# Windowed mix and ELU MLP on one core: prologue with the first mix through PSUM, weight splits moved, blocks 0 and 1 transposed by TensorE

### What does this kernel compute?

```python
w = weight_gen - np.max(weight_gen, axis=-1, keepdims=True)
w = np.exp(w)
w = w / (np.sum(w, axis=-1, keepdims=True) + 1e-09)
x_pad = np.concatenate([np.zeros((B, pad, D), dtype=np.float32), x], axis=1)
idx = np.arange(S)[:, None] + np.arange(K)[None, :]
x_unf = x_pad[:, idx, :].reshape(B, S, K, H, group)
out = np.einsum('bshk,bskhg->bshg', w, x_unf)
...
h = x @ w_in
g = np.where(h > 0.0, h, alpha * (np.exp(np.minimum(h, 0.0)) - 1.0))
return (g @ w_out).astype(np.float32)
```

### Which lines change?

- The softmax weights of blocks 0 and 1 are made together, by VectorE and ScalarE. The table of ScalarE is loaded by an instruction of its own, and ScalarE issues six of block 0's eight halo loads.
- The weights are loaded in four parts each, behind block 0's x.
- Block 0's mix is shared two tiles to two. VectorE keeps its softmax weights, four of seven products and the running sum in PSUM.
- ScalarE writes the high half of five weight parts a second time into free PSUM banks (`mirror`), where VectorE reads it to make the low half. The other seven low halves are made by GpSimd, between the steps of block 1's mix; their high halves by ScalarE between the chunks of block 0.
- Block 0's first three chunks are computed in two halves of 256 tokens.
- Block 1 is transposed by TensorE too, in two steps behind chunks 13 and 14 of block 0; from block 2 on VectorE transposes as before, one chunk later.

The diff, cut to its core:

```diff
+    X_AFTER = (13, 14)
...
+    def ring(b):
+        steps = []
+        for f in range(CHUNKS):
+            steps.append(("h", f))
+            if not b.has_previous and f in X_AFTER:
+                steps.append(("x", X_AFTER.index(f)))
+        return steps
...
+        WIN_PARTS = [slice(a, a + d_ff // 4) for a in range(0, d_ff, d_ff // 4)]
...
+        SPLIT_AT = {1: ("out", 1), 2: ("in", 2), 3: ("rest", 2), 5: ("out", 2), 6: ("in", 3), 7: ("rest", 3),
+                    9: ("out", 3)}
+        HI_ORDER = [("in", 0), ("rest", 0), ("in", 1), ("rest", 1), ("out", 0)] + [SPLIT_AT[i] for i in sorted(SPLIT_AT)]
+        LO_ORDER = HI_ORDER[:5]
+        PLO_ORDER = HI_ORDER[5:]
...
-            return (4, 9) if b.has_previous else (6, 11)
+            return (6, 11) if b.first else (5, 10)
...
-        VECTOR_TILES = 3
-        VMIX = 6
+        VECTOR_TILES = 2
+        VMIX = 8
+        BANK_TAPS = 4
...
+        def reach_back(eng, n, at):
+            before = halo - n * TILES
+            for lo, hi in REACH_PARTS:
+                eng.dma_start(xwin[at + lo:at + hi, n, 0:before, :],
+                              x_v[at + lo - 1:at + hi - 1, RUN - before:RUN, :]).then_inc(s_reach[n], 16)
...
+            for n in range(2):
+                sp.dma_start(wg[:, n, :], wg_v[:, n * TILES:(n + 1) * TILES, :]).then_inc(s_wg[n], 16)
...
+            sp.wait_ge(s_zero, 1)
+            reach_back(sp, 0, 0)
+            sp.wait_ge(s_x[0], 16)
...
+            load_win(0)
+            load_win(1)
+            load_wout(0)
             sp.dma_start(xwin[:, 1, halo - TILES:, :], x_v[:, 0:2 * TILES, :]).then_inc(s_x[1], 16)
-            reach_back(1)
-            wout_v = w_out.rearrange("(f p) d -> p f d", p=P)
-            for a, part in enumerate(WOUT_PARTS):
-                sp.dma_start(wout_raw[:, part, :], wout_v[:, part, :]).then_inc(s_wout[a], 16)
+            sp.wait_ge(s_zero, 2)
+            for at in range(0, P, parts_per_batch):
+                reach_back(sp, 1, at)
+            load_wout(1)
...
+                if not b.first:
+                    sp.wait_ge(s_turned, b.count(1, -1))
...
+            zero, one_, two_ = Block(0, 0), Block(0, 1), Block(1, 0)
+            pool.wait_ge(s_vsoft, 2 * SOFTMAX)
+            nc.gpsimd.tensor_tensor(rows(probs[:, 0, :])[:, VECTOR_TILES * heads:, :],
+                                    rows(probs[:, 0, :])[:, VECTOR_TILES * heads:, :],
+                                    spread(first_rec[:, 0:ROWS], kernel)[:, VECTOR_TILES * heads:, :],
+                                    ALU.mult).then_inc(s_psoft, 1)
+            pool.wait_ge(s_psoft, 5)
+            pool.wait_ge(s_x[0], 16)
+            pool.wait_ge(s_reach[0], 16 * batch * len(REACH_PARTS))
+            products(0, VECTOR_TILES, TILES)
+            pair_sums(zero, VECTOR_TILES)
+            last_sums(zero, VECTOR_TILES)
+            nc.gpsimd.tensor_tensor(rows(probs[:, 1, :]), rows(probs[:, 1, :]), spread(first_rec[:, ROWS:], kernel),
+                                    ALU.mult).then_inc(s_psoft, 1)
+            pool.wait_ge(s_psoft, 6)
+            pool.wait_ge(s_x[1], 16)
+            pool.wait_ge(s_reach[1], 16 * batch * len(REACH_PARTS))
+            pool.wait_ge(s_vmix, VMIX)
+            pool.wait_ge(s_add, ADDS)
+            products(1, 0, TILES // 2, last=False)
+            products(1, TILES // 2, TILES)
+            low_half("out", 1)
+            low_half("in", 2)
+            low_half("rest", 2)
+            pair_sums(one_)
+            shifted(two_)
+            low_half("out", 2)
+            low_half("in", 3)
+            low_half("rest", 3)
+            last_sums(one_)
+            guarded(two_)
+            low_half("out", 3)
+            def body(b):
+                q = b.parity
+                if b is not two_:
+                    shifted(b)
+                    guarded(b)
+                scaled(b, wrec[:])
+                if b is not two_:
+                    low_parts(b.count(1, -2), 1 - q)
+                pool.wait_ge(s_psoft, b.count(SOFTMAX, 3))
+                pool.wait_ge(s_x[q], b.per_parity(16, 16))
+                pool.wait_ge(s_add, b.count(ADDS))
+                products(q, 0, TILES)
+                pair_sums(b)
+                last_sums(b)
+            body(two_)
+            body(Block(1, 1))
...
+            nc.scalar.preload_act_table(ACT.Exp)
+            act.wait_ge(s_zero, 1)
+            for at in range(parts_per_batch, P, parts_per_batch):
+                reach_back(act, 0, at)
+            def hi_half(kind, a):
+                hi, _, raw = split_of(kind, a)
+                if kind == "out":
+                    act.wait_ge(s_wout[a], 16)
+                else:
+                    act.wait_ge(s_win[a], 48)
+                nc.scalar.activation(hi, raw, ACT.Copy).then_inc(s_whi, 1)
+            def mirror(kind, a, banks):
+                _, _, raw = split_of(kind, a)
+                if kind == "out":
+                    raw = raw.rearrange("p (a f) d -> p a f d", a=2)
+                nc.scalar.activation(banks.bitcast(F32R), raw, ACT.Copy).then_inc(s_mirror, 1)
+            act.wait_ge(s_psoft, 2)
+            nc.scalar.activation(probs[:], probs[:], ACT.Exp).then_inc(s_esoft, 2)
+            for kind, bank in (("in", slot[2][:]), ("rest", slot[3][:])):
+                hi_half(kind, 0)
+                mirror(kind, 0, bank)
+            hi_half("in", 1)
+            hi_half("rest", 1)
+            act.wait_ge(s_vmix, VMIX)
+            mirror("in", 1, acc[0])
+            hi_of_pair(0, 0, 0, 1)
+            mirror("rest", 1, acc[1])
+            hi_half("out", 0)
+            mirror("out", 0, wout_banks())
+            hi_of_pair(0, 1, 1, 2)
...
+                for pos, (kind, i) in enumerate(ring(b)):
+                    s = slot_of(b, pos)
+                    if kind == "h":
+                        act.wait_ge(s_filled, ring_count(b, pos))
+                        ge(act, s_g, b.count(CHUNKS, i - 1))
+                        nc.scalar.activation(em[:, i % 2, :], slot[s][:], ACT.Exp).then_inc(s_exp, 1)
+                    else:
+                        hi_of_pair(1 - q, i, s, ring_count(b, pos))
...
+                    if not b.has_previous and kind == "h" and i in SPLIT_AT:
+                        hi_half(*SPLIT_AT[i])
...
+            both = wg[:].rearrange("p q (r k) -> p (q r) k", k=kernel)
+            both_probs = probs[:].rearrange("p q (r k) -> p (q r) k", k=kernel)
+            def spread(t, k):
+                return t.unsqueeze(2).broadcast_to([P, t.shape[1], k])
+            for q in range(2):
+                dve.wait_ge(s_wg[q], 16)
+            nc.vector.tensor_reduce(first_max[:], both, AX.X, ALU.max).then_inc(s_vsoft, 2)
+            dve.wait_ge(s_vsoft, 2)
+            nc.vector.tensor_tensor(both_probs, both, spread(first_max[:], kernel), ALU.subtract).then_inc(s_psoft, 2)
+            dve.wait_ge(s_esoft, 2)
+            nc.vector.tensor_reduce(first_sum[:], both_probs, AX.X, ALU.add).then_inc(s_vsoft, 2)
+            dve.wait_ge(s_vsoft, 4)
+            nc.vector.tensor_scalar_add(first_sum[:], first_sum[:], EPS).then_inc(s_psoft, 2)
+            dve.wait_ge(s_psoft, 4)
+            nc.vector.reciprocal(first_rec[:], first_sum[:]).then_inc(s_vsoft, 2)
+            n_rows = VECTOR_TILES * heads
+            end = VECTOR_TILES * d_model
+            banks = acc_all[:].rearrange("p (k n) -> p k n", n=BANK)[:, :, 0:end]
+            dve.wait_ge(s_vsoft, 6)
+            nc.vector.tensor_tensor(slot[1][:, 0:n_rows * kernel].rearrange("p (r k) -> p r k", k=kernel),
+                                    both_probs[:, 0:n_rows, :], spread(first_rec[:, 0:n_rows], kernel),
+                                    ALU.mult).then_inc(s_vmix, 1)
+            dve.wait_ge(s_vmix, 1)
+            dve.wait_ge(s_x[0], 16)
+            dve.wait_ge(s_reach[0], 16 * batch * len(REACH_PARTS))
+            nc.vector.tensor_tensor(banks.rearrange("p k (r g) -> p k r g", g=group),
+                                    taps_of(0, 0, VECTOR_TILES, (0, BANK_TAPS)), bank_weights((0, BANK_TAPS)),
+                                    ALU.mult).then_inc(s_vmix, 1)
+            nc.vector.tensor_tensor(prod[:, BANK_TAPS:, 0:end].rearrange("p k (r g) -> p k r g", g=group),
+                                    taps_of(0, 0, VECTOR_TILES, (BANK_TAPS, kernel)), bank_weights((BANK_TAPS, kernel)),
+                                    ALU.mult).then_inc(s_vmix, 1)
+            dve.wait_ge(s_vmix, 3)
+            nc.vector.tensor_tensor(prod[:, BANK_TAPS:, 0:end], banks[:, 0:half, :], prod[:, BANK_TAPS:, 0:end],
+                                    ALU.add).then_inc(s_vmix, 1)
+            total = banks[:, half, :]
+            for k in range(half - 1):
+                dve.wait_ge(s_vmix, 4 + k)
+                nc.vector.tensor_tensor(total, total, prod[:, BANK_TAPS + k, 0:end], ALU.add).then_inc(s_vmix, 1)
+            dve.wait_ge(s_vmix, 6)
```

(158 more changed lines are left out.)

223 lines of the change are left out of this document (82 added, 141 removed).

### What did one profiled run look like?

The page is one execution under the profiler, slowest core; times in us unless marked ns, Lnnn a source line. Parts: engine busy times, 40 slices in busy tenths (PEclk is TensorE's granted clock), DMA queues, the critical chain, the costliest instruction groups (busy, mean ns, idle before and its releaser), DMA issues.

```text
span 1224.8 us, 19582 instructions
## 1 busy us (share of the span) xinstructions
PE 1184.6 (97%) x6662; PEld 1072.9 (88%) x6662; DVE 787.3 (64%) x1298; ACT 954.7 (78%) x1773; POOL 783.3 (64%) x360
## 2 busy tenths in 40 slices
PE   2799999999999999999999999999999999999998
PEld 1688999999999999999999999999999999999998
DVE  7956666666666666666666666666666666666655
ACT  3577888787888787888787888787888787888786
POOL 8676566776656776566776656776566776666700
PEclk9899999999999999999999999999999999999999
DMA  7211222211222211222211222211222211221100
GB/s 230 63 49 31 80 80 79 73 55 31 79 79 79 74 53 30 79 79 79 72 56 30 79 79 79 74 51 33 79 79 79 74 53 31 79 79 43 37 20 14
DMA packets 52301, 80.27 MB, mean 66 GB/s; under 512 B 5416, under 2 KB 35492, under 8 KB 52256
## 3 DMA queue, kind: packets, MB, share of 16 engines
q1 hardware_dynamic: 52256, 79.82, 21.2%
HBM read 55.03 MB, written 24.77 MB: 65 GB/s over the span
## 4 chain that ended last, share of the span: by engine, by line
PE 92%; POOL 4%; issue 2%; DVE 1%; DMA 0%; SPq 0%; POOLq 0%; ACT 0%; DVEq 0%
PE slot L648 47%; PE acc L654 28%; PE acc L658 17%; POOL prod L362 2%; POOL prod L366 1%; DVE prod L520 0%; POOL prod L369 0%; DVE prod L524 0%; POOL win_rest_lo L338 0%; POOL prod L370 0%; DMA xwin<-in_x_dram 0%; SPq L259 0%; POOL wsum L342 0%; DVE prod L528 0%; POOL probs L332 0%
## 5 line engine op out<-in xcount | busy, mean ns | idle before, releaser
L602 DVE SCALAR_TENSOR_TENSOR slot<-em,slot 128x512 f32<-128x512 f32 x512 | 356.4, 696 | 407.0 <-ACT em L479 401.8
L654 PE MATMUL acc<-wout,g_hi 128*128 128x384 f32 x2048 | 463.2, 339 | 9.2 <-DVE g_lo L608 9.2
L476 ACT ACTIVATE em<-slot 128x512 f32<-128x512 f32 x512 | 305.2, 596 | 191.5 <-PE slot L648 191.3
L654 PEld LDWEIGHTS acc<-wout,g_hi 128*128 128x128 f32 x2048 | 374.2, 188 | 51.6 <-issue 9.5
L608 DVE TENSOR_TENSOR g_lo<-slot,g_hi 128x512 fp32r<-128x512 f32 x511 | 349.1, 683 | 0.0
L479 ACT ACTIVATE em<-em 128x512 f32<-128x512 f32 x512 | 323.4, 632 | 16.3
L658 PE MATMUL acc<-wout,g_lo 128*128 128x192 f32 x2048 | 327.2, 267 | 4.0 <-DVE g_lo L608 4.0
L658 PEld LDWEIGHTS acc<-wout,g_lo 128*128 128x128 f32 x2048 | 312.1, 190 | 7.0 <-DVE g_lo L608 4.6
L362 POOL TENSOR_TENSOR prod<-xwin,probs 128x5376 f32<-128x5376 f32 (+1 forms) x32 | 308.4, 9638 | 8.4 <-POOL xt L391 6.6
L485 ACT ACTIVATE g_hi<-slot 128x512 fp32r<-128x512 f32 x511 | 297.3, 582 | 16.4 <-DVE slot L602 16.4
L648 PE MATMUL slot<-xt,win_hi 128*128 128x512 f32 x512 | 215.1, 420 | 2.7 <-DVE xt L565 2.7
(11 more groups left out here) (54 smaller groups left out, 550.1 us busy)
## 6 DMA issues: line engine op xcount, KB each, us to landing
xwin<-in_x_dram SPq DMA_DIRECT2D x30, 960.0 KB, 5.0
out_dram<-outs SPq DMA_DIRECT2D x32, 384.0 KB, 2.4
turned_dram<-turned SPq DMA_DIRECT2D x124, 96.0 KB, 2.0
x_main<-turned_dram SPq DMA_DIRECT2D x31, 256.0 KB, 2.8
x_rest<-turned_dram SPq DMA_DIRECT2D x62, 128.0 KB, 3.0
wg<-in_weight_gen_dram SPq DMA_DIRECT2D x32, 112.0 KB, 2.2
wout_raw<-in_moe_w_out_dram SPq DMA_DIRECT2D x4, 384.0 KB, 9.3
win_raw<-in_moe_w_in_dram SPq DMA_DIRECT2D x1, 768.0 KB, 6.4
```

The costliest lines, as they stand in the source:

```text
L476: nc.scalar.activation(em[:, i % 2, :], slot[s][:], ACT.Exp).then_inc(s_exp, 1)
L602: nc.vector.scalar_tensor_tensor(out=slot[s][:], in0=em[:, i % 2, :], scalar=0.0, in1=slot[s][:], op0=ALU.min, op1=ALU.max).then_inc(s_g, 1)
L654: pe.matmul(acc[j][:, 0:2 * d_model], g_hi[:, f % GBUFS, chunk(j)], wout[:, f, :], start=(f == 0), stop=False)
```

### How fast was the old version?

| | |
|---|---|
| median of three runs | 1227.78 us (1226.43 to 1228.07) |
| profiled execution, its time | 1226.57 us |
| profiled execution, span | 1224.8 us |
| TensorE (PE) busy | 1184.6 us, 97% of the span |
| ScalarE (ACT) busy | 954.7 us, 78% |
| VectorE (DVE) busy | 787.3 us, 64% |
| GpSimd (POOL) busy | 783.3 us, 64% |
| mean granted TensorE clock | 0.994 of full speed |

### Faster or slower?

Faster: a run takes 1.7% less time than it did.

| | before | after |
|---|---|---|
| median | 1227.68 us (1226.43 to 1228.07) | 1206.77 us (1206.37 to 1207.18) |
| profiled execution, its span | 1224.8 us | 1205.1 us |
| PE busy | 1184.6 us | 1183.6 us |
| first product of block 0 starts | 24.97 us | 16.57 us |
| four chunks of it are done | 31.9 us | 27.8 us |

The medians are of four executions each. The ratio of the times is 0.9831, with a 95% interval of 0.9814 to 0.9848, so the change is faster beyond the noise. The forecast was 1209.5 us, between 1202 and 1219.

What follows compares the result with a forecast made beforehand. TensorE was taken to set the end, never idle from the third block on, so gains lie in the first 95 us: 1227.8 - 8 - 9.2 - 4.0 + 1.2 + 2 = about 1209.5 us, between 1202 and 1219.

Steps and rivals of the forecast that it cites:

- The start: Block 0's start: VectorE and GpSimd both mix at full rate, putting the first three chunks about 8 us earlier.
- The stall of 9.2 us: TensorE waits 9.2 us for VectorE's 10.19 us w_out subtraction, which spans GpSimd's 9.70 us product; claimed to go.
- The stall of 4.0 us: VectorE's later wait for block 2's mix costs 4.0 us; claimed to go, with the turn two chunks later.
- Given back: Costs: six more TensorE transposes, about 1.2 us; block 0's extra ScalarE copies and waits for GpSimd, some 2 us.
- the way to slower: GpSimd never regains its lead, each of some 30 blocks waits about 1 us: about 1239 us; chance of slower 0.05.

### Why was the prediction right?

**The main cause.** Before, TensorE began block 0 late and then stood still twice, for 9.15 us behind the first product of block 0's first four chunks (a chunk is 128 hidden columns) and for 3.95 us in block 1. The changed kernel begins earlier, and the two waits are down to 0.5 and 0 us. Of the gain the two waits with the clock lost behind them make 17.2 us and the earlier start 4.1 us (the sum is below). That the first wait went for good hangs on when block 1's mix is needed. GpSimd ended this mix at 51.6 us, and VectorE turned it behind chunk 6 of block 0, at 53.4 us; so TensorE could have passed that chunk at most some 2 us sooner, whatever held it up before. Now TensorE transposes block 1 itself, behind chunk 13, at 51.3 us. GpSimd ends the mix only 2.0 us earlier, at 49.6 us, but in time. Two runs show that this later need is decisive: with it at chunk 8 the changed kernel took 12.2 us more, with a wait of 10.1 us at the transposes; and the kernel before gained 8.0 us when its turns of blocks 1 and 2 came four and two chunks later and GpSimd made w_out's low halves, where block 2's later turn with such low halves (at other places among GpSimd's work), but with block 1's turn as before, gave 2.7 us.

Block 2's mix follows from it. Its product on GpSimd begins at 55.10 us instead of 71.54. Before, GpSimd stood 15.6 us for the steps of block 2's softmax, which VectorE and ScalarE make between the chunks of block 0, so they come when TensorE gets there; the last comes 13.6 us earlier now (54.0 instead of 67.6 us), though it stands one chunk later. The other 2.9 us are block 1's low half, which is no longer GpSimd's. The changed kernel turns block 2 at 76.17 us, 0.3 us after its mix is ready, instead of 92.40 us. What TensorE's transposes, the new places of the softmax steps and the new order of the loads are worth alone, with all else as before, was not run.

**The start, forecast at 8 us.** The mechanism held: with its operands in PSUM VectorE is not excluded by GpSimd. With that undone alone, the changed kernel took 1215.95 us instead of 1206.77. VectorE's two tiles ended at 14.5 us and GpSimd's at 19.1 us, where 13 and 18 were forecast. The term was over-sized, since it took the early half for the whole: the first product begins 8.4 us earlier, but only for half the tokens; the other half waits for GpSimd's mix (19.1 us), the transposes and ScalarE until 22.28 us, so that four chunks are done 4.1 us earlier (27.8 against 31.9 us). ScalarE's copies of five high halves into PSUM brought about 1 us more than they cost: without them the kernel took 1208.1 us, and the first second product (g by w_out) started 1.0 us later.

**The stall of 9.2 us.** It went, at 8.7 us net, since 0.5 us of wait is left before the first second product. But the reason given, that VectorE's subtraction of a w_out part spans GpSimd's product, named only the first of two causes in a row. When GpSimd made these low halves and nothing else changed, the kernel took 1228.36 us against 1227.43: VectorE then stood 12.9 us at block 1's turn. When GpSimd's product was cut in two, so that the subtraction took 5.43 us instead of 10.19, the wait fell by 5.5 us, but two of 1.0 us came up behind it, and the time fell by 2.4 us. The step that failed is to take the 9.2 us as free once its last releaser is gone. The sum came out since the change also moves block 1's transposition, which the forecast did not count on for this.

**The stall of 4.0 us.** It was put down to VectorE, which stands in its program order until block 2's mix is ready. Right in cause and size. Block 2's turn two chunks later, alone, gave 4.0 us (1223.43 instead of 1227.43 us): 3.5 us of wait went there, and 1.7 us of clock behind it should have gone too (see below); why the two did not give 5.2 us stays open. With the changed order GpSimd ended that mix at 75.9 us where 73 was forecast.

**Given back.** Forecast were 1.2 us for TensorE's six transposes of block 1 and 2 us for ScalarE and GpSimd. The transposes and the gaps beside them cost some 1.3 us: two chunk periods are 2.63 and 3.29 us instead of 2.29. Of the 2 us only the 0.5 us of wait counted above is seen.

**What the sum left out** is the clock. Before, TensorE idled for 9.15 us, and its granted clock was 0.50 from 41.0 to 45.4 us, 1.2 of 2.4 GHz; matmuls kept the half pace until 46.7 us. The two chunk periods from 41.04 to 48.42 us took 7.38 us instead of 4.58, 2.8 us more. (By an estimate from the rows some 0.5 us of it would have been lost at full clock too, since the second period also needs a low half that VectorE has ready only at 46.66 us.) Behind the second stall four matmuls took 1.17 us instead of 0.42 and the next five 2.15 instead of 1.17, 1.7 us more. From 27 us on the changed kernel has no stretch at the lower level. So the sum is 4.1 + 8.7 + 4.0 + 2.8 + 1.7 - 1.3 = 20.0 us, where the spans of the two profiles differ by 19.7 us; the medians differ by 20.9 us, as the profiled execution before was among the faster ones (1226.57 us). The terms of the forecast add up to 18.0 us, or 1209.8 us rather than the 1209.5 written. That this came so near is in part luck: half of the start was missing, and the clock and the small costs of ScalarE and GpSimd made up for it. GpSimd did not fall behind, the way to slower: the steady stage takes 73.3 us for two blocks, as before.

### What carries over to other kernels?

A wait is worth its length only if nothing behind it in the chain is late as well: before counting it, look for the next thing that the waiting engine will ask for, and when that will be ready. Where a helper engine works a block ahead, asking for its result later, by a route that leaves the helper free for its next block, can be worth more than making the helper faster: here block 1's mix was ready only 2.0 us earlier, but needed behind chunk 13 instead of 6. What the helper itself waits for, if it stands in the program order of the other engines, comes as late as they do. And where VectorE and GpSimd must work at the same time, put one of VectorE's two inputs in PSUM.

### What did the runs show of the hardware?

- VectorE's instructions with two SBUF inputs and GpSimd's exclude each other for whole instructions and take turns. A subtraction of 768 elements took 10.19 us beside a GpSimd product of 9.70 us, and 5.43 us when that was cut in two. With weights in PSUM VectorE's product of 1,152 elements took 1.35 us beside the same kind of GpSimd work; with them in SBUF, 6.10 us. The Trainium skill's page "SBUF — State Buffer", section "SBUF: two separate sides", says that the port pair which the two engines share is "an exclusive lock, not a bandwidth split", and that VectorE needs it for two SBUF inputs, against a GpSimd instruction that reads SBUF; these traces agree.
- TensorE's matmuls run at half pace at the start although the profile's granted clock says 1.00. In the changed kernel matmuls of 256 columns follow each other every 0.21 us until 26.3 us, and the same ones every 0.12 us in a stretch (32.9 to 33.1 us) of the run with the first mix in SBUF, also at a granted 1.00. In the kernel before matmuls of 512 columns follow every 0.43 us until 29.4 us and every 0.23 us from there, the clock column at 1.00 throughout. That column alone would not have told it.
- The load of ScalarE's table took 1.28 us and began at 0.73 us with its own instruction, and at 0.75 us without: its own instruction did not bring it forward.
